# Attention and two mixtures on one core: which tile's scores are computed early

**Trace summary.** One profiled execution on the slowest core, in us unless ns is written; L12 is line 12 of the kernel. 1 busy time (PEld: TensorE's weight loads), 2 busy tenths in 40 slices (PEclk: granted clock), 3 DMA queues, 4 the chain that ended last, 5 costly groups with the idle time before them and its releaser, 6 DMA issues.

```text
span 1223.0 us, 19527 instructions
## 1 busy us (share of the span) xinstructions
PE 1182.2 (97%) x6636; PEld 1057.8 (86%) x6636; DVE 870.1 (71%) x1551; ACT 683.0 (56%) x1224; POOL 649.3 (53%) x403
## 2 busy tenths in 40 slices
PE   5888999999999999999999999999999999999998
PEld 4766889999999998899889998999889988998877
DVE  7999997789888961456746565555564647887876
ACT  7866657677777665442343333333333337888776
POOL 4867975566565667753487666666666630000000
PEclk8999999999999999999999999999999999999999
DMA  8034334232433333332243221223222122222230
GB/s 181 25 95 152 110 121 128 71 113 88 129 112 103 100 99 103 115 119 70 75 132 95 69 95 63 86 65 94 69 85 75 43 66 86 69 70 84 89 129 35
DMA packets 149446, 113.41 MB, mean 93 GB/s; under 512 B 31744, under 2 KB 123904, under 8 KB 149376
## 3 DMA queue, kind: packets, MB, share of 16 engines
q1 hardware_dynamic: 149376, 112.50, 29.7%
HBM read 105.40 MB, written 7.08 MB: 92 GB/s over the span
## 4 chain that ended last, share of the span: by engine, by line
PE 89%; DVE 5%; ACT 2%; POOL 2%; issue 1%; DMA 0%; SPq 0%; ACTq 0%; DVEq 0%; POOLq 0%
PE ps L1095 17%; PE ps L922 15%; PE ps L935 15%; PE ps L1156 14%; PE ps L1279 8%; PE ps L1223 8%; PE ps L807 4%; PE ps L754 2%; DVE top L1750 2%; DVE work L1752 2%; PE ps L787 2%; POOL s_sb L2260 1%; PE ps L802 1%; POOL e_sb L2263 1%; PE ps L743 0%
## 5 line engine op out<-in xcount | busy, mean ns | idle before, releaser
L2181 POOL TENSOR_TENSOR w_lo<-w_raw,w_hi 128x1024 fp32r<-128x1024 f32 x90 | 219.0, 2433 | 149.0 <-DVE e_sb L1746 81.2
L1306 ACT ACTIVATE w_hi<-w_raw 128x1024 fp32r<-128x1024 f32 (+1 forms) x172 | 179.9, 1046 | 0.9 <-DMA w_raw<-in_k 0.9
L1750 DVE MAX8 top<-work 128x8 f32<-128x576 f32 x216 | 152.4, 747 | 0.0
L922 PE MATMUL ps<-x_hi,w_hi 128*128 128x384 f32 (+3 forms) x384 | 128.7, 335 | 1.6 <-POOL w_lo L2181 0.9
L922 PE MATMUL ps<-x_hi,w_lo 128*128 128x384 f32 (+3 forms) x384 | 127.4, 332 | 0.0
L922 PE MATMUL ps<-x_lo,w_hi 128*128 128x384 f32 (+3 forms) x384 | 127.2, 331 | 0.0
L1095 PE MATMUL ps<-w_hi,h_lo 128*128 128x512 f32 x296 | 117.1, 396 | 0.0
L1095 PE MATMUL ps<-w_lo,h_hi 128*128 128x512 f32 x296 | 116.9, 395 | 0.0
L1095 PE MATMUL ps<-w_hi,h_hi 128*128 128x512 f32 x296 | 115.3, 390 | 0.0
L1752 DVE MATCH_REPLACE8 work<-top,work 128x576 f32<-128x576 f32 x144 | 105.9, 743 | 0.0
L1905 DVE SCALAR_TENSOR_TENSOR h_lo<-m_r,h_hi 128x384 fp32r<-128x384 f32 x96 | 94.1, 998 | 14.5 <-ACT h_hi L1607 14.2
(11 more groups left out here) (209 smaller groups left out, 3256.9 us busy)
## 6 DMA issues: line engine op xcount, KB each, us to landing
w_raw<-in_moe_w SPq DMA_DIRECT2D x288, 256.0 KB, 3.0
w_raw<-in_moe_w_in SPq DMA_DIRECT2D x32, 256.0 KB, 2.7
w_raw<-in_moe_w_out SPq DMA_DIRECT2D x32, 256.0 KB, 3.1
spill<-y_out SPq DMA_DIRECT2D x5, 768.0 KB, 4.4
y_in<-spill SPq DMA_DIRECT2D x5, 768.0 KB, 4.3
vones<-in_v SPq DMA_DIRECT2D x8, 256.0 KB, 5.7
q_parts<-in_q SPq DMA_DIRECT2D x8, 256.0 KB, 4.0
out<-acc SPq DMA_DIRECT2D x8, 256.0 KB, 2.6
```

Source lines behind the costliest of these rows:

```text
L922: last = nc.tensor.matmul(ps[:, bank, 0:w], wt[:, s, 0, c * P:(c + 1) * P], xt[:, c, token:token + w], start=(n == 0), stop=(n == len(term ...
L1306: return nc.scalar.activation(dst, src, ACT.Copy)
L1750: last = v_.max(top[:, b, op // 2, :], src)
L2181: g_.tensor_tensor(w_lo[:, s, :, :].rearrange("p a n -> p (a n)"), w_raw[:, s, :, :].rearrange("p a n -> p (a n)"), w_hi[:, s, :, :].rearr ...
```

**Starting point.**

| what | value |
|---|---|
| device time, median of 3 runs | 1232.37 us (1230.83 to 1232.47) |
| profiled execution: time, span | 1224.87 us, 1223.0 us |
| TensorE (PE) busy | 1182.2 us, 97% |
| VectorE (DVE) busy | 870.1 us, 71% |
| ScalarE (ACT) busy | 683.0 us, 56% |
| GpSimd (POOL) busy | 649.3 us, 53% |
| chain that ended last | PE 89%, DVE 5%, ACT 2%, POOL 2%, issue 1% |

**Computes.**

```python
scores = scale * np.matmul(q, k.transpose(0, 1, 3, 2))
kth = np.partition(scores, -top_k, axis=-1)[..., -top_k:-top_k + 1]
scores = np.where(scores >= kth, scores, -1000000000.0)
attn = np.exp(scores - np.max(scores, axis=-1, keepdims=True))
x = (attn / (np.sum(attn, axis=-1, keepdims=True) + 1e-09)) @ v   # to 1152 x 512
for e in range(8):
    out += P[:, e:e + 1] * (np.maximum(x @ w1[e], 0.0) @ w2[e])
h = out @ w_in
return (h * np.tanh(softplus(h))) @ w_out
```

**Patch.** The parked tile becomes the mixed tile 4. Its scores (8 matmuls a head) are computed between tile 1, head 6, and tile 2, head 4, in the one pair of banks 4 and 5; the first expert's output moves to bank 6 for that. Tile 3 is treated like tiles 1 and 2: its queries are loaded, split in parts and transposed, its scores are computed in the tile, and GpSimd masks its heads 1, 3, 5 and 7. Tile 3 has one chunk a head; the double chunks move to heads 0 and 2 of tile 4. On GpSimd, tile 4 is written out before the loop over the tiles that follow.

```diff
-    PARKED = MIX - 1
+    PARKED = MIX
...
+        YA_FIRST = YA_BANK + 1
...
-        POOL_ALL, POOL_TILES = MIX - 2, MIX - 1
+        POOL_ALL, POOL_TILES = MIX - 2, MIX
...
         def chunk_at(T, h):
-            if isinstance(T, int) and T == PARKED and h > LAG:
-                return T - MIX + 3, (h - LAG) * 2 - 1
+            if isinstance(T, int) and T == MIX and h < LATER:
+                return T - MIX + 2, h + NF - LAG + (h + 1) // 2
...
         def second_chunk(T, h):
-            if isinstance(T, int) and T == PARKED and h > LAG:
-                return T - MIX + 3, (h - LAG) * 2
+            if isinstance(T, int) and T == MIX and h in (0, 2):
+                return T - MIX + 2, h + NF - LAG + h // 2 + 1
             return None
...
         def in_parts(T):
-            return with_masks(T) and T != PARKED
-        PARK_AT = {(0, 6): (0,), (0, 7): (1, 2), (1, 0): (3,), (1, 1): (4,), (1, 2): (5,), (1, 3): (6,), (1, 4): (7,)}
+            return with_masks(T)
+        def in_twos(T):
+            return not isinstance(T, int) or T > MIX
+        PARK_AT = {(1, 6): (1,), (1, 7): (2,), (2, 0): (3,), (2, 1): (4,), (2, 2): (5,), (2, 3): (6,), (2, 4): (7,)}
...
             def park_scores(h):
                 if h == 0:
-                    pe.wait_ge(park_q, 4)
+                    pe.wait_ge(k_copied, KEYS_1)
                 else:
                     pe.wait_ge(park_copied, h)
                 for j in range(2):
-                    for part in range(2):
-                        last = nc.tensor.matmul(ps[:, park_bank(h) + j, 0:HALF], PARK_Q[:, part, h, :],
-                                                k_s[:, 0, h // 2, (h % 2 * 2 + j) * HALF:(h % 2 * 2 + j + 1) * HALF],
-                                                start=(part == 0), stop=(part == 1))
+                    for b, r, n in reversed(MIXED):
+                        for part in range(2):
+                            last = nc.tensor.matmul(ps[0:r + n, PARK_BANK + j, 0:HALF], PARK_Q[:, part, h, 0:r + n],
+                                                    k_s[:, b, h // 2, (h % 2 * 2 + j) * HALF:(h % 2 * 2 + j + 1) * HALF],
+                                                    start=(part == 0), stop=(part == 1))
...
+                    if isinstance(T, int) and (T, h) == (1, 6):
+                        park_scores(0)
...
             def tile_with_chunks(T, following=True):
                 for h in range(H):
                     expert, f = chunk_at(T, h)
                     hidden_low(expert, f)
+                    if isinstance(T, int) and (T, h) == (MIX, 1):
+                        mask(T - 1, 7)
...
             normalised(2, 1)
             chunk_a(*chunk_at(3, 3))
+            mask(3, 1)
             hidden_low(*chunk_at(3, 4))
             x_low(2)
             split_lo(9, 1)
             chunk_a(*chunk_at(3, LAG))
-            turned_low(MIX, 0)
+            mask(3, 3)
             for h in range(LAG + 1, H):
-                chunk_a(*chunk_at(PARKED, h))
-                chunk_a(*second_chunk(PARKED, h))
-            with pool.Fori(MIX, NT - 1) as T:
+                chunk_a(*chunk_at(3, h))
+            mask(3, 5)
+            tile_with_chunks(MIX)
+            with pool.Fori(MIX + 1, NT - 1) as T:
                 tile_with_chunks(T)
```

More of the change, by code:

```diff
@@ L351, in park_raw @@
             return park_parts[:, g * HH:(g + 1) * HH, 1, :].bitcast(F32)
-        PARK_Q = w_hi[:, 0:2, :, :].rearrange("p s a n -> p (s a n)").rearrange("p (a h n) -> p a h n", a=2, h=H)
+        PARK_Q = w_hi[:, 2:4, :, :].rearrange("p s a n -> p (s a n)").rearrange("p (a h n) -> p a h n", a=2, h=H)
         PARK_Q_BANKS = (4, 5, 6, 7)
-        def park_bank(h):
-            return 4 if h in (0, 2) else 6
+        PARK_BANK = 4
         def score_tile(T, h):
@@ L363, in scored @@
         def scored(T, h):
-            return head(T, h) if isinstance(T, int) and T <= PARKED else head(T, h) - H
+            return head(T, h) if isinstance(T, int) and T < PARKED else head(T, h) - H
         Q_FLAT = q_parts[:, :, :, :].rearrange("p h a d -> p (h a d)")
@@ L376, in turned @@
         def turned(T, g):
-            return 4 * PARKED + 2 * (T - MIX) + g + 1
+            return 4 * MIX + 2 * (T - MIX - 1) + g + 1
         def x_bank(T):
@@ L554, in load_queries, with load_twice @@
                 sp.dma_start(raw_queries(slice(REST, P)), q_v[high[0], bass.ds(high[1], REST)]).then_inc(q_in, 16)
-            def load_twice(T, *places):
+            def load_twice(T, b, start):
                 sp.wait_ge(q_tr, turned(T, 0) - 1)
[L559 to L563, removed]
+                for a in range(2):
+                    sp.dma_start(Q_TWICE[:, :, a, :], q_v[b, bass.ds(start, P)]).then_inc(q_in, 16)
             def load_weights(step, s, up, down):
@@ L611, in _ @@
             load_values(0)
-            for g in range(2):
-                sp.dma_start(park_raw(g), q_v[0, PARKED * P:PARKED * P + P, g * HH:(g + 1) * HH, :]).then_inc(park_in, 16)
+            for b in range(B):
+                sp.dma_start(park_parts[b * REST:(b + 1) * REST, :, 1, :].bitcast(F32), q_v[b, TB * P:S]).then_inc(park_in, 16)
             load_keys(1, slice(0, HH), MAIN_1)
@@ L628, in _ @@
                 load_first(f)
+            next_queries(3, (0, 3 * P), (0, 3 * P + REST))
             for f in range(NF):
@@ L634, in _ @@
                     spill_out(0)
-            load_ahead(1, lambda: load_twice(MIX, (0, TB * P), (1, TB * P)))
+            load_ahead(1)
             with sp.Fori(MIX, NT - 1) as T:
-                load_ahead(T - MIX + 2, lambda: load_twice(T + 1, (1, (T - MIX) * P)), behind=RING)
+                load_ahead(T - MIX + 2, lambda: load_twice(T + 1, 1, (T - MIX) * P), behind=RING)
             with sp.Fori(NT - MIX + 1, E - 1) as e:
@@ L739, in twice_transposed @@
             def twice_transposed(T, g):
-                pe.wait_ge(q_in, 32 * T + 16)
+                pe.wait_ge(q_in, 32 * T - 16)
                 for i in range(HH):
@@ L832, in tile_body @@
                     if with_masks(T):
-                        if h in (1, 2) and not first and in_parts(T):
+                        if h in (1, 2) and not first:
                             pe.wait_ge(q_copied, 4 * T + h + 2)
-                    else:
+                    elif in_twos(T):
                         if h in (0, 4):
-                            pe.wait_ge(q_split, turned(T, h // 4) - 4 * PARKED)
+                            pe.wait_ge(q_split, turned(T, h // 4) - 4 * MIX)
                         if h == 2:
@@ L840, in tile_body @@
                     if following and with_masks(T + 1):
-                        if h in (6, 7) and in_parts(T + 1):
+                        if h in (6, 7):
                             pe.wait_ge(q_copied, 4 * T + h - 1)
-                    elif following and h == 6:
+                    elif following and in_twos(T + 1) and h == 6:
                         pe.wait_ge(q_copied, turned(T + 1, 0))
@@ L862, in tile_body @@
                         queries_transposed(T, h + 2)
-                    if h == 1 and not with_masks(T):
+                    if h == 1 and in_twos(T):
                         pe.wait_ge(pt_copied, head(T - 1, h + 4) + 1 + FREE)
@@ L874, in tile_body @@
                         queries_transposed(T + 1, h - 5)
-                    if h == 5 and following and not with_masks(T + 1):
+                    if h == 5 and following and in_twos(T + 1):
                         pe.wait_ge(pt_copied, head(T, h - 4) + 1 + FREE)
@@ L893, in tile_body @@
                     if early and before is not None and h == LAG - 1:
-                        if T == 1:
-                            pe.wait_ge(park_copied, H)
                         x_transposed(T - 1)
@@ L900, in tile_body @@
                         if h == 1:
-                            pe.wait_ge(park_copied, 3)
+                            pe.wait_ge(park_q, 4)
                         else:
@@ L951, in down_first @@
             def down_first(f):
-                if f == 0:
-                    pe.wait_ge(k_copied, KEYS_1)
                 pe.wait_ge(raw_down[f % RING], 16 * (f // RING + 1))
                 pe.wait_ge(ha_relu, f + 1 + FREE)
-                nc.tensor.matmul(ps[:, YA_BANK, 0:DM], h_f[:, f % 2, 0:P], w_raw[:, f % RING, 1, :],
+                nc.tensor.matmul(ps[:, YA_FIRST, 0:DM], h_f[:, f % 2, 0:P], w_raw[:, f % RING, 1, :],
                                  start=(f == 0), stop=(f == NF - 1)).then_inc(first_used, 1)
@@ L1353, in parked_scores @@
                 act.wait_ge(park_ready, h + 1)
-                copy(parked(h).rearrange("p (j n) -> p j n", j=2), ps[:, park_bank(h):park_bank(h) + 2, 0:HALF]).then_inc(park_copied, 1)
+                copy(parked(h).rearrange("p (j n) -> p j n", j=2), ps[:, PARK_BANK:PARK_BANK + 2, 0:HALF]).then_inc(park_copied, 1)
             def queries_high(T):
@@ L1369, in twice_copied @@
```

(18 more changed lines are left out.)

**After the run.** New time over old: 1.0068, so slower.

| what | before | after |
|---|---|---|
| device time, median of 16 runs | 1226.36 us (1223.41 to 1232.47) | 1235.6 us (1229.69 to 1240.82) |
| ratio after : before | | 1.0068, 95% interval [1.005, 1.0085] |
| profiled execution: time, span | 1224.87, 1223.0 us | 1235.47, 1233.7 us |
| granted TensorE clock over that span | 0.993 | 0.983 |

A forecast was written before the change was run, and what follows sets the result against it. VectorE was taken to bound up to about 161 us, TensorE from 180 us. Filled idle (3 to 4 us) and lost masks (1 to 2), less 1 to 2 taken back, gave about 3 us less: 1229.2 us, range 1225.6 to 1232.8.

The forecast's parts named there:

- I take back 1 to 2 us: Tile 3: transposes sometimes wait for GpSimd's longer masks and fewer chunks fill TensorE's gaps, costing 1 to 2 us.
- The sentence for the slower side: GpSimd's in-order masks hold back low weight parts, TensorE starves into tile 4: 1236 us; slower by over 0.2% had chance 0.15.
- transposes will sometimes wait for its longer masks: Tile 3: TensorE's transposes sometimes wait for GpSimd's masks, part of the 1 to 2 us taken back.
- the 3 us of the sum: Whole kernel: the gains less what was taken back come to about 3 us less time.
- about 6 us at best: Mixed tile's scores move to tiles 1 and 2, where TensorE idles; less tile 3's scores, about 6 us at best.
- as forecast: Moved scores fill TensorE's idle: about 9 us to fill in 100 to 161 us, about half counted, 3 to 4 us.
- VectorE's lost masks: Tile 3: VectorE loses four masks, 3 us or more, half while it still bounds: 1 to 2 us earlier.

The follow-up runs named there:

- the kernel with the late wait: The changed kernel with only GpSimd's wait for VectorE's masks at tile 4, head 2, moved behind the second chunk: 1227.09 us, ratio 1.0012 to the kernel before.

**Why the prediction was wrong.**

Forecast were 1229.2 us, about 3 us less than before, with 0.15 for slower by over 0.2%. Measured were 1235.6 against 1226.36 us, ratio 1.0068. The forecast started from 1232.37 us, 6 us above the kernel's later median, and that made the miss look smaller: 6.4 us in the time, some 12 us in the difference.

**The main cause** is one wait on GpSimd, which the prediction did not see. In tile 4 GpSimd waits, at head 2, for VectorE's mask of head 1 before it splits the weights for head 3. The weights are split two chunks ahead, and the change gives head 2 two chunks, so TensorE comes to head 3 with the split not made: it idles 5.16 us, its next 12 matmuls take 4.21 us in place of 2.10, at half clock, and the 9 behind them 2.69 in place of 2.08, together 7.9 us. With that wait moved behind the second chunk and nothing else changed, the kernel took 1227.09 us (ratio 1.0012): 8.5 us less than the changed kernel by the medians, 6.9 us by the ratios.

**The step that failed** was "I take back 1 to 2 us", the term of the sum for GpSimd's in-order work. It priced late masks and fewer chunks only, and on GpSimd's spare time (9.6 us of idle in 140 to 180 us). Spare time says nothing of order: GpSimd was idle for 7.08 us at the very place where TensorE waited for it. In place of 1 to 2 us the term measured some 13 us: with that wait and the order of two masks mended, the ratio was 0.996 in place of 1.0068. The diff moves the double chunks into a tile whose GpSimd program has a wait between hidden part and split, which tile 3's did not have; the prediction read the diff for the amounts of work and not for that. The sentence for the slower side named low weight parts held back, starvation into tile 4, and 1236 us, which is near to what came. But it blamed the masks, which are the smaller part, and not the wait: with VectorE masking tile 3 the masks' waits were gone, the wait of 5.16 us came twice, and the ratio stayed at 1.0067.

**A second cost of the same kind**, in part foreseen ("transposes will sometimes wait for its longer masks"), was much larger than 1 to 2 us. TensorE waits 2.29 and 2.12 us for the masks of tile 3, heads 1 and 3:

```profile
157.19 0.66 PE L790 MATMUL ps<-ident,e_sb 128*128 128x128 f32 x4 [2.29 <-POOL e_sb L2271]
...
175.11 1.08 PE L790 MATMUL ps<-ident,e_sb 128*128 128x128 f32 x4 [2.12 <-POOL e_sb L2271]
```

Each mask stood behind a weight split that was less urgent: with the masks put first, TensorE's waits for splits from 140 to 220 us were 0.8 us in all (with the wait in tile 4 out of the way). With the two masks put before the split and the wait in tile 4 kept, the kernel took 1228.29 us (ratio 1.0027), 7.3 us less than the changed one by the medians and 5.0 by the ratios. So two waits of together 4.4 us may cost more than their length. The clock is part of the reason at most: from 140 to 180 us it was granted at 0.87, 0.96, 0.96 and 1.00 in the profiles of four kernels with these waits, and at 1.00 in the three with the masks moved.

**The gain was there**, and nearly twice as large as the 3 us of the sum. With all of tile 3 masked by VectorE and GpSimd's waits in tile 4, heads 0 and 2, both put behind the second chunks, the kernel took 1219.41 us (0.9952), 5.8 us less than the kernel before beside it. That is near the "about 6 us at best" that the prediction had for moving the mixed tile's scores, before any deduction. No run splits the 5.8 us into terms, so part of the agreement may be luck. From 60 to 140 us TensorE's idle fell from 12.5 to 6.3 us, as forecast.

**The masks on GpSimd gained nothing.** The forecast gave VectorE's lost masks 1 to 2 us. With the wait in tile 4 put right, the kernel took 1219.66 us with the masks on GpSimd and well placed, and 1219.41 us with them on VectorE. On the kernel before, the masks on GpSimd gave 1.007 [1.0044, 1.0095] in their first places and 1.0009 [0.9992, 1.0026] well placed.

**The clock was no term of the sum at all.** The share of the span that the granted clock falls short, (1 − clock) x span, averaged 17.9 us over the 16 executions of the changed kernel, and 9.5 to 11.7 us over the kernel before in three sets of 17 to 27. With GpSimd's wait behind the second chunk it was 15.5 us, and with the two masks moved as well 10.1 us. By this reckoning low clock makes up some 6 to 8 us of the slowdown; TensorE's idle as a whole, 40.8 and 41.4 us, did not grow, because the moved scores had filled as much as the new waits took. Emptying tiles 0 and 1 may have a part in it, but that is not shown: from 40 to 50 us the clock was granted at 0.50 in the changed kernel's profile and 0.88 in that of the kernel before, yet kernels with the same program there as the changed one got up to 0.91, and with the same as the one before down to 0.52. With 32 matmuls put back there, whose results nobody reads, it was 1.00 in four kernels, and their ratios were lower by 0.0019 to 0.0023 (1.0068 to 1.0046, 1.0012 to 0.9989, 0.996 to 0.9941, 0.9952 to 0.9929), about 2.5 us; by the medians they were 0.6 to 3.5 us lower. The intervals overlap in each pair, but all four go the same way. It stays open how that reaches the end, as VectorE is busy without a pause from 40 to 50 us in the changed kernel.

**What to carry to other kernels.**

When a change doubles the work of one engine in a step, read what every other engine does in order at that step, and look for a wait that stands ahead of something the doubled engine needs next. A helper's share of idle time does not show whether it is late: it was idle for 7.08 us where it cost 5.16 us, and moving one wait by a few lines was worth 7 to 8.5 us. Price a new pause of TensorE with what its clock does behind it, and before dropping a change that measured slower, look in its trace for a single wait: this one was 0.4% faster once one wait and two masks on GpSimd had been moved by a few lines.

**What the runs showed of the hardware.**

Low clock does not need a long pause, and the same work does not always get the same clock. In the changed kernel the granted clock fell from 1.00 to 0.50 at about 39 us, behind waits of 0.47 and 1.33 us, the only ones since 28 us, and it was back at about 52 us. In the kernel with the late wait, whose program is the same up to tile 4, it fell at the same place behind waits of 0.46 and 1.33 us and was back at about 41 us. With 32 more matmuls spread over tiles 0 and 1 it was 1.00 from 40 to 50 us in all four kernels. A clock read from one profile is therefore weak evidence for what a change did to it.

A GpSimd operation beside it stretches VectorE's masks. In the kernel after, the same instruction takes 2.01 us while GpSimd splits weights (200.80 to 203.21 us), and 0.82 us while GpSimd waits:

```profile
201.81 2.01 DVE L1750 SCALAR_TENSOR_TENSOR e_sb<-score_rows,top,e_sb 128x576 f32<-128x576 f32 x1 [3.35 <-ACT e_sb L1390]
...
210.88 0.82 DVE L1750 SCALAR_TENSOR_TENSOR e_sb<-score_rows,top,e_sb 128x576 f32<-128x576 f32 x1 [7.06 <-ACT e_sb L1390]
```

The Trainium skill states it ("GPSIMD Engine Reference", key points): GpSimd shares its SBUF interfaces with VectorE and contends with VectorE instructions that have two SBUF inputs. The trace agrees, with 2.01 against 0.82 us. It is a possible reason for `pair_done`, which keeps GpSimd's splits away from VectorE's masks; that was not tried by itself.
